# GpSimd's own-step products behind level 6, a gate product behind level 5, and output products that wait for the gate products they read

## What was changed

The step `gate` is split into three names, `gate` for TensorE, `silu` for ScalarE and `hid` for VectorE, so that the list can place them apart. In all places but one they stand together where `gate` stood. In passes 2 and later `hid` 10 moves behind level 5. GpSimd's own products wait, in passes 2 to 10, also for the last level product of slot 1. Each of `out` 0 to 5 waits for the gate products up to the last that it reads, where `out` 0 alone waited for all twelve.

```diff
-    ("lev", "level", 4), ("pre", "phase", 1), ("lev", "blocks", 0), ("glu", "gate", 10),
-    ("lev", "level", 5), ("fin", "logits", 0), ("glu", "gate", 11),
+    ("lev", "level", 4), ("pre", "phase", 1), ("lev", "blocks", 0), ("glu", "gate", 10), ("glu", "silu", 10),
+    ("lev", "level", 5), ("glu", "hid", 10), ("fin", "logits", 0), ("glu", "gate", 11), ("glu", "silu", 11), ("glu", "hid", 11),
...
                                     pool.wait_ge(a_high[u], (i + 1) * A_COPIES - 1 + ONE)
+                                if "fin" in stages:
+
+                                    pool.wait_ge(p_level[U - 1], (i + 1) * LEVELS)
                                 pool.wait_ge(qk_loaded[u], (i + 2) * 32)
...
-                            elif step == "gate":
+                            elif step == "hid":
                                 f = x
                                 dve.wait_ge(sm["act_ready"], m * NF + f + 1)
...
-                            elif step == "gate":
+                            elif step == "silu":
                                 f = x
                                 act.wait_ge(sm["gv_ready"], m * NF + f + 1)
...
                                 s_, part = divmod(x, OUT_PARTS)
                                 if x == 0:
                                     pe.wait_ge(sm["wo_loaded"], 16)
-                                    pe.wait_ge(sm["h_ready"], (m + 1) * NF + ONE)
                                     pe.wait_ge(sm["lg_copied"], m + ONE)
+                                if s_ == 0:
+
+                                    pe.wait_ge(sm["h_ready"], m * NF + NF // OUT_PARTS * (part + 1) + ONE)
                                 elif part == 0:
```

More of the change, by code:

```diff
@@ L88 @@
     ("lev", "turn", 4), ("lev", "turn", 5), ("glu", "turn_in", 0), ("fin", "out", 11), ("pre", "recip", 0),
-    ("lev", "turn", 6), ("lev", "turn", 7), ("lev", "first", 0), ("pre", "recip", 1), ("glu", "gate", 0),
-    ("lev", "turn", 8), ("lev", "turn", 9), ("pre", "quotients", 0), ("pre", "quotients", 1), ("glu", "gate", 1),
+    ("lev", "turn", 6), ("lev", "turn", 7), ("lev", "first", 0), ("pre", "recip", 1), ("glu", "gate", 0), ("glu", "silu", 0), ("glu", "hid", 0),
+    ("lev", "turn", 8), ("lev", "turn", 9), ("pre", "quotients", 0), ("pre", "quotients", 1), ("glu", "gate", 1), ("glu", "silu", 1), ("glu", "hid", 1),
@@ L91 @@
     ("lev", "turn", 10), ("lev", "turn", 11), ("lev", "first", 1), ("fin", "square", 0), ("fin", "square", 1),
[L92 to L95, removed]
@@ L96 @@
-    ("lev", "level", 4), ("pre", "phase", 1), ("lev", "blocks", 0), ("glu", "gate", 10),
-    ("lev", "level", 5), ("fin", "logits", 0), ("glu", "gate", 11),
+    ("lev", "level", 0), ("fin", "route", 0), ("glu", "gate", 2), ("glu", "silu", 2), ("glu", "hid", 2), ("glu", "gate", 3), ("glu", "silu", 3), ("glu", "hid", 3), ("pre", "tangent", 0), ("pre", "tangent", 1),
+    ("lev", "level", 1), ("pre", "double", 0), ("pre", "double", 1), ("glu", "gate", 4), ("glu", "silu", 4), ("glu", "hid", 4), ("glu", "gate", 5), ("glu", "silu", 5), ("glu", "hid", 5),
@@ new lines @@
+    ("lev", "level", 2), ("pre", "angle", 0), ("glu", "gate", 6), ("glu", "silu", 6), ("glu", "hid", 6), ("glu", "gate", 7), ("glu", "silu", 7), ("glu", "hid", 7),
+    ("lev", "level", 3), ("pre", "angle", 1), ("pre", "phase", 0), ("glu", "gate", 8), ("glu", "silu", 8), ("glu", "hid", 8), ("glu", "gate", 9), ("glu", "silu", 9), ("glu", "hid", 9),
+    ("lev", "level", 4), ("pre", "phase", 1), ("lev", "blocks", 0), ("glu", "gate", 10), ("glu", "silu", 10),
+    ("lev", "level", 5), ("glu", "hid", 10), ("fin", "logits", 0), ("glu", "gate", 11), ("glu", "silu", 11), ("glu", "hid", 11),
@@ L136 @@
     ("next", "abs", 0), ("next", "abs", 1),
-    ("lev", "level", 0), ("next", "signs", 1), ("pre", "roots", 0), ("pre", "roots", 1), ("wts", "high", 14), ("glu", "gate", 0), ("wts", "split", 14), ("glu", "gate", 1), ("wts", "low", 14), ("wts", "high", 15), ("pre", "sums", 0),
-    ("lev", "level", 1), ("pre", "sums", 1), ("wts", "split", 15), ("wts", "low", 15), ("wts", "high", 16), ("glu", "gate", 2), ("wts", "split", 16), ("wts", "low", 16), ("wts", "high", 17), ("pre", "recip", 0),
-    ("lev", "level", 2), ("pre", "quotients", 0), ("wts", "split", 17), ("glu", "gate", 3), ("wts", "low", 17), ("glu", "gate", 4), ("pre", "recip", 1), ("pre", "quotients", 1),
@@ L140 @@
[L140 to L143, removed]
+    ("lev", "level", 0), ("next", "signs", 1), ("pre", "roots", 0), ("pre", "roots", 1), ("wts", "high", 14), ("glu", "gate", 0), ("glu", "silu", 0), ("glu", "hid", 0), ("wts", "split", 14), ("glu", "gate", 1), ("glu", "silu", 1), ("glu", "hid", 1), ("wts", "low", 14), ("wts", "high", 15), ("pre", "sums", 0),
@@ new lines @@
+    ("lev", "level", 1), ("pre", "sums", 1), ("wts", "split", 15), ("wts", "low", 15), ("wts", "high", 16), ("glu", "gate", 2), ("glu", "silu", 2), ("glu", "hid", 2), ("wts", "split", 16), ("wts", "low", 16), ("wts", "high", 17), ("pre", "recip", 0),
+    ("lev", "level", 2), ("pre", "quotients", 0), ("wts", "split", 17), ("glu", "gate", 3), ("glu", "silu", 3), ("glu", "hid", 3), ("wts", "low", 17), ("glu", "gate", 4), ("glu", "silu", 4), ("glu", "hid", 4), ("pre", "recip", 1), ("pre", "quotients", 1),
@@ new lines @@
+    ("lev", "level", 3), ("pre", "tangent", 0), ("pre", "tangent", 1), ("pre", "double", 0), ("pre", "double", 1), ("glu", "gate", 5), ("glu", "silu", 5), ("glu", "hid", 5), ("glu", "gate", 6), ("glu", "silu", 6), ("glu", "hid", 6),
+    ("lev", "level", 4), ("pre", "angle", 0), ("pre", "angle", 1), ("glu", "gate", 7), ("glu", "silu", 7), ("glu", "hid", 7), ("glu", "gate", 8), ("glu", "silu", 8), ("glu", "hid", 8),
+    ("lev", "blocks", 0), ("lev", "level", 5), ("pre", "phase", 0), ("glu", "gate", 9), ("glu", "silu", 9), ("glu", "hid", 9), ("glu", "gate", 10), ("glu", "silu", 10), ("glu", "hid", 10),
@@ L144 @@
+    ("lev", "level", 6), ("pre", "phase", 1), ("pre", "own", 0), ("glu", "gate", 11), ("glu", "silu", 11), ("glu", "hid", 11),
     ("lev", "turn_back", 0), ("pre", "own", 1), ("finA", "out", 0),
```

## What the kernel has to compute

```
# 1: per batch and head, t = 0..767; a is scaled so that |a| <= 0.999
S_re, S_im = a_re*S_re - a_im*S_im + outer(k_t, v_t), a_re*S_im + a_im*S_re
y_t = q_t @ S_re
# 2: 3072 tokens of 384, hidden width 1536
xn = x / rms(x) * rms_g
x  = (silu(xn @ w_gate) * (xn @ w_val)) @ w_out
# 3: expert = argmax of the cosine with eight embeddings, weighted with its softmax
out = gate * (relu(x @ w1[expert]) @ w2[expert])
```

## Where the time went without the edit

| | |
|---|---|
| time before, median of 3 | 1297.86 us (1290.02 to 1299.03) |
| profiled execution | 1297.79 us, its span 1296.0 us |
| TensorE busy | 1184.5 us (91%) |
| VectorE busy | 825.1 us (64%) |
| ScalarE busy | 619.3 us (48%) |
| GpSimd busy | 365.9 us (28%) |
| mean granted clock of TensorE | 0.971 |

### One profiled run, no edit

How to read it: one execution, slowest core, us unless ns; L and a number is a source line. 1 busy time by engine, 2 the same in 40 slices (tenths; PEclk the granted TensorE clock), 3 DMA queues, 4 the chain that set the end, 5 groups by cost and what they waited for, 6 DMA issues and landing times. The chain is left out here.

```text
span 1296.0 us, 46210 instructions
## 1 busy us (share of the span) xinstructions
PE 1184.5 (91%) x20003; PEld 1031.2 (80%) x20003; DVE 825.1 (64%) x1551; ACT 619.3 (48%) x1322; POOL 365.9 (28%) x345
## 2 busy tenths in 40 slices
PE   1778899899999989999999999899978999999996
PEld 1456879687887969687787969688857999999996
DVE  5886867686786758677785768545117554455553
ACT  4766464654637454564636454453322443343442
POOL 7131341433315041433415042300003122222221
PEclk9889999999999999999999999999997999999998
DMA  6221320210303021110303020000005634434411
GB/s 158 63 63 39 100 64 14 45 33 13 66 3 76 3 48 30 39 41 3 76 3 75 4 45 9 14 16 3 14 13 146 221 133 144 137 131 132 136 38 30
DMA packets 153380, 78.35 MB, mean 60 GB/s; under 512 B 130715, under 2 KB 144571, under 8 KB 153200
## 3 DMA queue, kind: packets, MB, share of 16 engines
q1 hardware_dynamic: 144800, 59.04, 17.2%
q0 software_dynamic: 4384, 11.88, 3.2%
q10 hardware_dynamic: 4016, 4.73, 1.1%
HBM read 66.15 MB, written 11.06 MB: 60 GB/s over the span
## 5 line engine op out<-in xcount | busy, mean ns | idle before, releaser
L964 PE MATMUL pO<-wo_sb,hid 128*128 128x384 f32 x576 | 214.9, 514 | 5.0 <-issue 3.1
L964 PEld LDWEIGHTS pO<-wo_sb,hid 128*128 128x128 f32 x576 | 107.6, 199 | 67.1 <-issue 15.4
L770 ACT ACTIVATE silu<-pGV 128x256 f32<-128x256 f32 x144 | 55.1, 383 | 219.3 <-PE pGV L952 218.7
L950 PE MATMUL pGV<-xT_hi,wg_hi 128*128 128x256 f32 x432 | 134.1, 310 | 0.4 <-DVE hid L618 0.4
L618 DVE TENSOR_TENSOR hid<-silu,pGV 128x256 f32<-128x256 f32 x144 | 59.4, 414 | 113.8 <-ACT silu L770 113.5
L1273 ACT ACTIVATE h_hi<-pH 128x256 fp32r<-128x256 f32 x128 | 49.0, 383 | 166.6 <-PE pH L1218 166.6
L951 PE MATMUL pGV<-xT_lo,wg_hi 128*128 128x256 f32 x432 | 121.6, 281 | 0.2 <-issue 0.2
L952 PE MATMUL pGV<-xT_hi,wg_lo 128*128 128x256 f32 x432 | 121.7, 282 | 0.0
L950 PE MATMUL pGV<-xT_hi,wv_hi 128*128 128x256 f32 x432 | 121.4, 281 | 0.0
L951 PE MATMUL pGV<-xT_lo,wv_hi 128*128 128x256 f32 x432 | 121.4, 281 | 0.0
L952 PE MATMUL pGV<-xT_hi,wv_lo 128*128 128x256 f32 x432 | 121.2, 281 | 0.0
(11 more groups left out here) (230 smaller groups left out, 3095.3 us busy)
## 6 DMA issues: line engine op xcount, KB each, us to landing
w_sb<-in_moe_w SPq DMA_DIRECT2D x18, 1536.0 KB, 10.3
re<-in_a_re SPq DMA_DIRECT2D x24, 192.0 KB, 2.9
im<-in_a_im SPq DMA_DIRECT2D x24, 192.0 KB, 3.4
qin<-in_q SPq DMA_DIRECT2D x24, 192.0 KB, 2.9
kin<-in_k SPq DMA_DIRECT2D x24, 192.0 KB, 3.6
vin<-in_v SPq DMA_DIRECT2D x24, 192.0 KB, 3.8
routed_rows<-x ACTq DMA_DIRECT2D x24, 192.0 KB, 2.3
wo_sb<-in_moe_w_gate SPq DMA_DIRECT2D x3, 768.0 KB, 6.2
```

The costliest lines, as they stand in the source:

```text
L950: mm.matmul(to, hi, x_hi[:, kk, :], start=(kk == 0), stop=False)
L964: ins = mm.matmul(pO[:, 0:HD], hid[:, f, s_ * P:(s_ + 1) * P], wo_sb[:, f, :], start=(f == 0), stop=(f == NF - 1))
```

## On the chip

New time over old: 0.9748, so faster.

The changed kernel takes 1262.39 us (1260.04 to 1264.64, four runs) beside 1295.35 us (1290.02 to 1299.03) for the kernel before. The ratio is 0.9748, with an interval of 0.9706 to 0.9791: 33 us less, where 31.2 were forecast. The time forecast was 1266.6 us, in a range of 1258 to 1281. The profiled execution's span went from 1296.0 to 1260.5 us.

What follows compares the result with a forecast made beforehand. TensorE was taken to set the pace, losing time to waits at level 6 and slow clock behind them. 17.9 + 0.67 + 1.4 + 11.2 = 31.2 us off 1297.8 gave 1266.6 us, range 1258 to 1281.

Steps and rivals of the forecast that it cites:

- part 1: GpSimd's own products held until VectorE ends level 6: TensorE's waits there and before `out` 0 go, 17.9 us.
- part 4: TensorE's clock behind level 6: with the waits gone, seven slow stretches of 1.6 us go, 11.2 us.
- Rival (a): TensorE's clock still falls behind level 6 although the waits are gone: 1277.8 us, chance 0.16.
- part 2: Gate 10's product behind level 5: nothing in the nine passes, 0.67 us in the last.
- part 3: Output products wait only for the gate products they read: 1.4 us, from the drain pass and pass 1.
- rival (b): TensorE's pauses inside groups of small matmuls grow, about 1.3 us in each of nine passes: 1278.3 us, chance 0.10.
- rival (d): Late own products hold up VectorE's state update and TensorE's output of slot 1: slower, above 1311 us, chance 0.03.

Runs made afterwards that it cites:

- The filled kernel: The kernel before with two more 128x384 matmuls on TensorE between slots 0 and 1 of level 6, passes 2 to 10: 1286.47 us, ratio 0.9924.
- Part 2 alone: The kernel before with only the split names and gate 10's product moved behind level 5: 1263.02 us, ratio 0.9745.

## Review

### Why the prediction was right, and where it was not

- **The waits** (part 1, 17.9 us). As worked out, in pass 6: level 5 in 2.67 us (2.66 forecast), level 6 up to `out` 0 in 2.01 (2.17), no wait left. What GpSimd waits for and its undisturbed 1.0 us came as forecast, and the rotation is late by 0.35 us in a forecast of 0 to 1.3, at no cost that the trace shows. One sign did not come as written: GpSimd's wait has the releaser `issue`, not VectorE. That the own products begin 0.13 to 0.14 us behind VectorE's last level product in all nine passes has to stand for it.
- **The clock** (part 4, 11.2 us). All seven stretches went. The filled kernel measures this term by itself: 10.8 us (7 to 13). Rival (a) is out; what it lived on, that the fall hangs on when the wait comes, is true (seven of nine, four of ten) but does not help without a wait.
- **Who earns it.** The step that failed is the attribution. The prediction is right that part 2 adds little once part 1 is made. But it made part 1 the cause of 17.9 + 11.2 us and left 0.67 for part 2, and never asked the other way round. Part 2 alone brings the same, and with it made part 1 adds nothing measurable. The sum came out right because the wait and the clock stand in it once, not because the prediction saw that either part cures them. Had they been given a price each by its own run, 31 and 34 us, the sum would have been about twice the measured gain.
- **Output waits** (part 3, 1.4 us). The two waits that it was to take are gone: of three waits in front of output products with the releaser "issue" before, 3.1 us, one of 1.3 is left. That one stands inside `out` 6 of pass 8, at the same instruction where it was 1.6 before, and is a pause of rival (b). By time part 3 is too small to be told from the spread in the changed kernel; alone, with the 0.18 us of nine passes on top, 3 us were worked out and 6 measured, with an interval of 1.8 to 9.
- **The pauses** (rival b) did not grow: L927 had 9.8 us in seven before and has 10.4 in seven. The waits at level 6 had not held them back; they stand at the same places of the stream.
- **The total** is 1.8 us beyond the forecast of the difference, well inside what the runs spread. The time is 4.2 us below the forecast 1266.6; the rest of that is the kernel before, whose median is 1295.35 us with the fourth run and was 1297.86 in the three that the forecast started from.

The same reasons make the slower rival (d) visible as far off: the second own product ended at 518.03, the reduction behind it at 518.62, and VectorE's state product began at 521.83 with 3.2 us idle before it.

### What to carry to other kernels

Price each part of a change alone and last, and not only in the order in which it is told: two parts may cure one wait, and then only one of them is needed. An instruction that another engine slows down costs nothing until the reader asks for it, so compare when it ends with when it is wanted; 1.1 us of an earlier start were worth as much as keeping GpSimd away. Where TensorE waits between small matmuls, look at the clock of the microseconds behind the wait and count the fall in its price, here 1.6 us in seven of nine passes with waits of 1.7.

### What the runs showed of the hardware

- Matmuls of no use, put into a wait of 1.7 us, made the kernel 10.8 us faster: the granted clock behind it stayed at 1.00 (2.4 GHz) in all nine passes. Without them a wait of 1.46 to 1.78 us was followed by some 3.4 us at 1.2 GHz in 11 of 19 cases (0.66 over five microseconds). The Trainium skill ("TensorE: Matmul & The Clock Gate", HAM oscillation) speaks only of longer waits in that section; here falls followed shorter ones too, and the measurement decides.
- VectorE and GpSimd held each other for about the length of an instruction: 0.68 us became 1.48 to 1.51 behind an own product, and an own product of 1.0 became 1.2 to 1.5. VectorE's reductions beside GpSimd kept their time (0.55 us each in pass 6, where the two took 0.99 together without GpSimd beside them before; GpSimd's products 1.00 and 1.01), which is the second half of the rule of the Trainium skill ("SBUF — State Buffer", Who interferes with whom); here the trace agrees.
- TensorE paused 1.0 to 2.2 us in seven of the groups of key-value products (48 small matmuls in 0.9 us), at places fixed in its instruction stream: 32 more ahead moved a pause by 32. The Trainium skill ("Runtime: NRT & Kernel Launch", Instruction fetch mechanics) says that the stream is refilled in blocks, with the crossing mostly hidden. Blocks fit what the shift showed; if the pauses are their crossings, these are not hidden here. That the fetch itself is what TensorE waits for was not measured apart.
